# Shorter work for a batch's first tile in the second attention block, and a new order of TensorE's work where the first attention ends

## The diff under test

It does four things.

- Tile 6 (doubles 4 and 5 of the second block) leaves out side 0 everywhere, as tile 0 did before: scores, bias, exp and normalising go over 128 columns instead of 232, a head has one transpose instead of two, and one product with the values instead of two.
- At the end of the first attention the attend of double 6 stands ahead of the transposes of double 7, on PE and in ACT's order.
- The first hidden product's chunk (0, 0) stands ahead of the attend of double 7, and the others follow as (0,1), (0,2), (0,3), (1,0) to (1,3).
- The loop over blocks 0 and 1 of layer 1 is unrolled on PE and ACT; block 1 no longer waits for weights on PE.

```diff
+        def used_sides(ab, d):
+            return (1,) if (BT * ab + d // 2) % TPB == 0 else (0, 1)
+        def used_keys(ab, d, at=0):
+            return slice(at + (OLD if used_sides(ab, d) == (1,) else 0), at + KEYS)
...
-                        mm = pe.matmul(ps_w[:, h, KEYS * p:KEYS * (p + 1)], mine[:, KEYS:QK], mine[:, 0:KEYS], start=True, stop=True)
+                        mm = pe.matmul(ps_w[:, h, used_keys(ab, d, KEYS * p)], mine[:, KEYS:QK], mine[:, used_keys(ab, d)],
+                                       start=True, stop=True)
...
-                    for j in range(2):
+                    for j in used_sides(ab, i // 2):
                         rows, cols = (P, slice(0, P)) if j == 0 and i == 0 else (side_rows[j], side_cols[j])
                         mm = pe.transpose(ps_o[0:rows, (2 * h + j) * P:(2 * h + j + 1) * P],
...
-                        for j in range(2):
+                        for j in used_sides(ab, d):
...
-                                           probT[rows, p, (2 * h + j) * P:(2 * h + j + 1) * P], start=(j == 0), stop=(j == 1))
+                                           probT[rows, p, (2 * h + j) * P:(2 * h + j + 1) * P],
+                                           start=(j == used_sides(ab, d)[0]), stop=(j == 1))
...
             first_turn_prob(DOUBLES - 2)
+            first_attend(DOUBLES - 2)
             first_turn_prob(DOUBLES - 1)
-            first_attend(DOUBLES - 2)
+            first_hidden(0, 0)
             first_attend(DOUBLES - 1)
-            for m, kc in ((0, 0), (0, 1), (1, 0), (0, 2), (0, 3), (1, 1), (1, 2), (1, 3)):
+            for m, kc in ((0, 1), (0, 2), (0, 3), (1, 0), (1, 1), (1, 2), (1, 3)):
                 first_hidden(m, kc)
-            with pe.Fori(0, BLOCKS - 1) as blk:
-                run_block(0, blk, True, "block", True, False)
+            for blk in range(BLOCKS - 1):
+                run_block(0, blk, True, "block", blk == 0, False)
...
@@ ScalarE: the same columns in exp and in the copy of probT, and
             first_turn_prob(DOUBLES - 2)
+            first_attend(DOUBLES - 2)
             first_turn_prob(DOUBLES - 1)
-            first_attend(DOUBLES - 2)
             first_attend(DOUBLES - 1)
...
-            with act.Fori(0, BLOCKS - 1) as blk:
+            for blk in range(BLOCKS - 1):
...
@@ VectorE: the same columns in score and norm
-                        dve.tensor_tensor_reduce(out=part, in0=dist[:, at:at + KEYS], in1=part,
+                        dve.tensor_tensor_reduce(out=part, in0=dist[:, used_keys(ab, d, at)], in1=part,
```

More of the change, by code:

```diff
@@ L799, in exps @@
                     for p in range(2):
-                        part = ps_w[:, h, KEYS * p:KEYS * (p + 1)]
+                        part = ps_w[:, h, used_keys(ab, d, KEYS * p)]
                         act.activation(part, part, ACT.Exp, bias=negmax[:, 0, p, h:h + 1], scale=-1.0,
@@ L807, in turn_prob @@
                 act.wait_ge(attended, s - p)
-                act.activation(probT[:, p, :], ps_o[:, :], ACT.Copy).then_inc(probT_ready, 1)
+                cut = slice(used_sides(ab, i // 2)[0], 2)
+                act.activation(probT[:, p, :].rearrange("p (h j t) -> p h j t", h=2, j=2)[:, :, cut, :],
+                               ps_o[:, :].rearrange("p (h j t) -> p h j t", h=2, j=2)[:, :, cut, :],
+                               ACT.Copy).then_inc(probT_ready, 1)
             def attend(ab, d):
@@ L1067, in norm @@
                 dve.wait_ge(prob_turned, s - 2)
+                cut = used_keys(ab, d)
                 for h in range(2):
-                    dve.tensor_tensor(prob[:, d % 2, :, h, :], ps_w[:, h, 0:2 * KEYS].rearrange("p (a j) -> p a j", a=2),
-                                      rden[:, :, h].unsqueeze(2).to_broadcast([P, 2, KEYS]), ALU.mult).then_inc(prob_ready, 2)
+                    dve.tensor_tensor(prob[:, d % 2, :, h, cut], ps_w[:, h, 0:2 * KEYS].rearrange("p (a j) -> p a j", a=2)[:, :, cut],
+                                      rden[:, :, h].unsqueeze(2).to_broadcast([P, 2, cut.stop - cut.start]),
+                                      ALU.mult).then_inc(prob_ready, 2)
             def attend(ab, d):
```

## The program it belongs to

```python
# attention, q/k/v: batch 2, heads 8, 768 positions, head size 64; n_global = 8, n_local = 96
scores = q @ k.T / sqrt(64) - slope[head] * dist          # bias by distance
keep   = (key < 8) | (0 <= query - key < 96)              # 8 global keys, 96 recent ones
a      = softmax(where(keep, scores, -1e9))
x      = (a @ v) laid out as [1536 tokens, 512]
# layer 1: d_model 512, d_ff 2048
h = x @ w_in;  g = max(h, 0) + alpha * min(h, 0);  x = g @ w_out
# layer 2: the same sizes, other weights
h = x @ w_in2; g = (a0 + a1 h + a2 h^2 + a3 h^3) / (1 + |b0||h| + |b1|h^2 + 1e-6);  out = g @ w_out2
```

## Baseline

| | |
|---|---|
| time, median of 3 runs | 619.54 us (619.43 to 619.58) |
| time of the profiled execution | 619.12 us |
| its span in the profile | 617.4 us |
| PE busy | 602.4 us, 98% of the span |
| DVE, ACT, POOL busy | 421.4, 309.6, 291.0 us |
| share of PE in the chain that ended last | 95% |
| granted TensorE clock | 0.999 |

### Profiler output for the unedited kernel

The page is one execution under the profiler, slowest core; times in us unless marked ns, Lnnn a source line. Parts: engine busy times, 40 slices in busy tenths (PEclk is TensorE's granted clock), DMA queues, the critical chain, the costliest instruction groups (busy, mean ns, idle before and its releaser), DMA issues.

```text
span 617.4 us, 9076 instructions
## 1 busy us (share of the span) xinstructions
PE 602.4 (98%) x3048; PEld 488.0 (79%) x3048; DVE 421.4 (68%) x657; ACT 309.6 (50%) x661; POOL 291.0 (47%) x244
## 2 busy tenths in 40 slices
PE   5999999999999999999999999999999999999996
PEld 3777777778778777788888888888888888888884
DVE  6946655553655556374545599888779888599884
ACT  5933443432344344221110488666588666687662
POOL 3589375000000000004444598887578677487672
PEclk9999999999999999999999999999999999999999
DMA  7574343110121010013322300000010000100001
GB/s 242 176 266 135 110 143 117 42 57 2 41 65 41 17 34 18 9 60 102 104 78 95 101 1 1 1 1 1 12 57 0 0 0 0 68 2 0 2 0 71
DMA packets 24980, 35.05 MB, mean 57 GB/s; under 512 B 1904, under 2 KB 16496, under 8 KB 24944
## 3 DMA queue, kind: packets, MB, share of 16 engines
q1 hardware_dynamic: 24656, 34.34, 17.0%
q10 hardware_dynamic: 288, 0.26, 0.1%
HBM read 31.45 MB, written 3.15 MB: 56 GB/s over the span
## 4 chain that ended last, share of the span: by engine, by line
PE 95%; DVE 1%; ACT 1%; DMA 1%; POOL 1%; issue 1%; POOLq 0%; DVEq 0%; ACTq 0%
PE ps_h L642 31%; PE ps_y L675 22%; PE ps_y L677 20%; PE ps_o L642 5%; PE ps_s L642 5%; PE ps_o L613 3%; PE ps_w L587 3%; PE ps_o L600 2%; PE ps_y L531 1%; PE ps_h L546 1%; DMA keys<-in_qk 1%; PE ps_h L573 1%; PE ps_o L560 1%; DVE prob L1036 1%; PE ps_s L560 0%
## 5 line engine op out<-in xcount | busy, mean ns | idle before, releaser
L642 PE MATMUL ps_h<-xy_hi,win_hi 128*128 (+1 forms) x280 | 111.8, 399 | 0.0
L1300 POOL TENSOR_TENSOR win_lo<-stage,win_hi 128x1024 fp32r<-128x1024 f32 x8 | 19.2, 2399 | 194.8 <-DVE win_hi L1088 194.8
L642 PE MATMUL ps_h<-xy_hi,win_lo 128*128 (+1 forms) x280 | 109.2, 390 | 0.0
L642 PE MATMUL ps_h<-xy_lo,win_hi 128*128 (+1 forms) x280 | 109.1, 390 | 0.0
L1112 DVE RECIPROCAL ps_h<-denom 128x512 f32<-128x512 f32 x24 | 80.6, 3360 | 17.2 <-POOL denom L1307 16.7
L1307 POOL TENSOR_TENSOR denom<-denom,q_abs 128x512 f32<-128x512 f32 x48 | 62.5, 1303 | 62.6 <-ACT denom L842 62.6
L822 ACT ACTIVATE g_hi<-g 128x512 fp32r<-128x512 f32 x48 | 30.2, 630 | 100.9 <-PE ps_y L675 62.0
L675 PE MATMUL ps_y<-g_hi,wout_hi 128*128 128x512 f32 x192 | 77.4, 403 | 0.4 <-ACT g_hi L822 0.4
L1096 DVE TENSOR_SCALAR g<-ps_h,alpha_sb 128x512 f32<-128x512 f32 x48 | 36.0, 751 | 58.9 <-PE ps_h L642 55.2
L675 PE MATMUL ps_y<-g_hi,wout_lo 128*128 128x512 f32 x192 | 74.9, 390 | 0.0
L677 PE MATMUL ps_y<-wout_hi,g_hi 128*128 128x512 f32 x192 | 74.8, 390 | 0.0
(11 more groups left out here) (140 smaller groups left out, 1193.2 us busy)
## 6 DMA issues: line engine op xcount, KB each, us to landing
keys<-in_qk SPq DMA_DIRECT2D x22, 360.0 KB, 3.9
vv<-in_vt SPq DMA_DIRECT2D x22, 256.0 KB, 3.1
stage<-in_w_in SPq DMA_DIRECT2D x8, 512.0 KB, 3.5
stage<-in_w_out SPq DMA_DIRECT2D x8, 512.0 KB, 3.7
out<-xy_raw SPq DMA_DIRECT2D x11, 256.0 KB, 2.2
xy_raw<-in_w_in SPq DMA_DIRECT2D x4, 512.0 KB, 5.4
xy_raw<-in_w_out SPq DMA_DIRECT2D x4, 512.0 KB, 6.3
xy_raw_lo<-in_w_in SPq DMA_DIRECT2D x4, 512.0 KB, 4.4
```

What stands on the lines that cost most here:

```text
L642: mm = pe.matmul(place, w[:, kc, cut], x[:, blk, kc, :], start=(kc == 0 and n == 0), stop=(kc == KC - 1 and n == 2))
L1300: pool.tensor_tensor(lo, raw, rounded, ALU.subtract).then_inc(w_ready, 1)
```

## Timing with the edit

About level: a run takes 0.34% less time than it did.

The changed kernel took 616.97 us (median of 7 runs, 616.77 to 617.55), beside 619.28 us (618.96 to 619.58, 7 runs) for the kernel before. The ratio is 0.9966, 95% interval 0.9956 to 0.9976: 2.3 us or 0.34% faster.

A forecast was written before the change was run, and what follows sets the result against it. PE was taken to bound the kernel in both places. Tile 6's some 2.2 us and the new order's 0.2 us, with nothing from unrolling, sum to 2.4 us: 617.1 us, range 616.6 to 618.1.

The forecast's parts named there:

- PE time in tile 6 counts one for one: Between 149 and 258 us PE is busy for all 109.00 us, so PE time taken out comes off the end.
- The sizes of the three terms: Tile 6 on PE: transposes 0.88 us, attends 0.93, scores 0.4 to 0.6, together some 2.2 us.
- The new order gives 0.2 us: End of the first attention: earlier attend 6 and first hidden chunk; first output starts near 41.1 us, gain 0.2 us.
- The first gate 0.2 to 0.35 us earlier: Start: hidden products end near 41.15 us, so the gate the first output waits for is ready 0.2 to 0.35 us earlier.
- The unrolled loop: Loop over blocks 0 and 1 on PE and ACT: unrolling removes no gap that the trace shows.
- The case of 3 us of stalls: Strongest opposing case: unrolled PE code, some hundreds of instructions more, stalls on loading; 620.1 us; chance of slower 0.03.

## Review

### Why the prediction was right, and which of its terms was not

The forecast was 617.1 us, within 616.6 to 618.1, and faster by over 0.2% with a chance of 0.90; the kernel took 616.97 us, 0.34% faster. **The main cause is TensorE's time in tile 6**: the stretch that holds it went from 113.41 to 111.01 us, 2.40 us shorter. With tile 6's PE work in full again, and only its VectorE and ScalarE work short, the kernel took 619.39 us beside 619.32 for the kernel before (this run has the new order too, which costs 0.3 us; its stretch with tile 6 was 113.42 us long, as before). The new order at the end of the first attention was no part of the gain: it cost 0.3 us.

- **That PE time in tile 6 counts one for one: right.** The forecast showed it with a stretch from 149 to 258 us, "where tile 6 may lie", and tile 6 doesn't lie there: its steps on PE stand between 89 and 123 us. That the same holds where they stand is luck as far as the forecast goes. PE had no idle time between 45.7 and 160 us before (114.30 us busy of 114.30) and none after, and behind tile 6 the changed kernel stays 2.2 us ahead to the last matmul, 609.48 against 611.68 us.
- **The sizes of the three terms: right in sum.** Forecast were 0.88 us for transposes, 0.93 for attends, 0.4 to 0.6 for scores, which adds up to 2.2 to 2.4; the forecast went on with the lower end, 2.2, and 2.4 was measured. With the scores put back to full width the stretch was 0.71 us longer; with the transposes put back too, another 0.73; the attends give the other 0.97. The forecast read the spacing inside a group of matmuls. For attends that was good. Two transposes fewer free 0.18 us a step, not 0.22. The scores gave 0.35 us each, where 0.2 to 0.3 were expected: 8 passes came down from 0.096 us apart to about 0.052 (0.096 − 0.35 / 8), below the 0.06 to 0.07 that the forecast put in.
- **The new order gives 0.2 us: wrong in sign.** The attend of double 6 and the first chunk of the first hidden product, chunk (0,0), moved forward, and that product's four chunks came ahead of the second product's. The forecast was that the first gate would be ready 0.2 to 0.35 us earlier, and the first output product, which reads it and had waited 0.35 us for it, would start near 41.1 us instead of 41.34. (The first gate is the activation of the first hidden product.) It costs 0.30 us. The new order alone, on the kernel before, took 619.53 us beside 619.26, and lengthened the stretch from the transposes of double 6 to the first score of the second attention from 15.61 to 15.94 us; the old order put back into the changed kernel took 616.78 us beside 617.09, and the stretch was 15.61 us again. The forecast had the right chain and dated its links too early: chunk (0,0) at 34.25 us, chunk (0,2), the first that reads the inputs written last, at 37.05, the end of the hidden products at 41.15. They were 34.46, 37.54 and 41.75 (in an execution that was 0.11 us early). Three things had been left out. Chunk (0,0) waited for ScalarE's copy of the transposes, which frees the bank of PSUM (the memory that matmuls write) that it writes, and not for its input. The pace at a start and at a change is slower than inside a group: the chunk took 0.87 us to the next step (34.46 to 35.33) where 3 × 0.23 were counted, 0.08 us of it behind the wait and 0.09 at the change to the attend. And the attend of double 7, with a chunk behind it, took 1.07 us (35.33 to 36.40), where an attend with another attend behind it took 0.93. PE thus reached the last input chunk, at 37.54 us, with 6 matmuls of the hidden products issued and 18 to go; in the old order 9 were issued by 37.43.
- **The first gate 0.2 to 0.35 us earlier: it came 0.24 us later.** ScalarE's copy of it ended at 41.44 us instead of 41.20, since the first hidden product itself ended later. It was no longer what PE waited for, only because PE's last hidden matmul had slipped by 0.92 us (40.60 to 41.52). The old wait of 0.35 us went that way, at a price above it; about 0.2 us came back behind it, since the 18 matmuls from the first output product to the first score took 4.17 us instead of 4.39.
- **The order of the two products was the part worth having.** The old attends and transposes, with the first hidden product ahead of the second, took 616.37 and 616.47 us in two runs, 0.6 us under the changed kernel. The stretch from the transposes of double 6 to the first score was 14.86 and 14.90 us there, 0.7 us shorter than before; with the two moves on top, as in the changed kernel, it was 15.91. By these lengths the moves themselves cost 1.0 us, and the order of the products hid all but 0.3 of it; by the medians the moves cost 0.6 us. Without the moves the last input chunks are ready before PE asks for them, since nothing was put ahead of the attend of double 7.
- **The unrolled loop: nothing, as forecast.** With the loop over blocks 0 and 1 unrolled, and nothing else, the kernel took 619.43 us beside 619.32, with 23 packets of instructions loaded on one queue instead of 18. The case of 3 us of stalls did not occur.

The errors had opposite signs: tile 6 gave 0.2 us more than forecast and the start 0.5 us less, 0.3 us too little in all. That the forecast time is nevertheless only 0.13 us off is luck: the kernel before measured 0.26 us lower beside the changed one (619.28) than the 619.54 that the forecast subtracted from, and the medians differ by 2.3 us where the two lengths give 2.1, which is within what executions of one kernel differ by.

### What to carry to other kernels

Where an engine is busy without a break, work taken out of it counts one for one, and the same cut on engines with slack counts nothing; so price a skipped tile by the bound engine's spacing alone. Before moving a piece of work forward to fill a wait, find the last link of the chain at whose end the engine waits next, and see whether the moved piece stands ahead of that link; here it delayed the last attend by 1.35 us, and the free gain lay in the order of the work behind the chain. Try the parts of such a move apart, each beside a kernel that differs in it alone: the attend ahead cost 1.2 us by itself (618.02 beside 616.78), the chunk ahead 1.8 to 1.9 (618.27 beside 616.37 and 616.47), and a change of order that gave 0.4 us by itself (616.37 beside 616.78) kept a part of the cost of the two together out of sight.

### What the runs showed of the hardware that was not expected

- A VectorE subtraction with two inputs in SBUF, 0.69 us by itself, took up to 1.80 us when it became ready just after a GpSimd subtraction had begun, and at the end of the first attention it went from 1.75 us to 0.69 once GpSimd was made to wait. That moved the kernel's time by 0.6 us (618.02 to 617.41), through a gate that PE waited for. A shift of PE's work by some tenths of a microsecond decides which of the two engines is first. This is the exclusion that the Trainium skill, "SBUF — State Buffer", section "SBUF: two separate sides", describes. The traces agree with it roughly: 1.06 us more, where it gives an estimate of 1.2 to 1.4 us from the length of the GpSimd work.
- After a wait of 0.3 us PE doesn't resume its pace at once. From the first output product to the first score of the second attention, the same 18 matmuls took 4.17 us in the changed kernel and in the version with the old attends and the first hidden product ahead, which don't wait ahead of them, and 4.39 to 4.49 us in the kernel before, with the old order put back, and with the loop unrolled alone, which wait. Of that, 0.12 to 0.16 us lie in the first eight matmuls behind the wait (1.93 to 1.97 us instead of 1.81). The rest lies at and behind the next hidden matmul, near 44 us. In these runs it starts only 0.15 to 0.19 us behind the end of VectorE's second gate, which comes late because the remainder ahead of it took 1.2 us; in the changed kernel it starts 0.58 us behind it. With the attend of double 6 ahead and GpSimd held back, the remainder took 0.69 us, that second part was gone, and the 18 matmuls took 4.34 us behind a wait of 0.26 us. The first one after the wait is followed after 0.33 us, those behind it after 0.23 to 0.24, the others after 0.2275, all at a granted clock of 1.00. Timeline of PE with the old order put back:

```profile
41.08 0.50 PE L685 MATMUL ps_y<-g_hi,wout_hi 128*128 128x512 f32 x1 [0.26 <-ACT g_hi L835]
41.42 0.40 PE L685 MATMUL ps_y<-g_hi,wout_lo 128*128 128x512 f32 x1
41.66 0.40 PE L685 MATMUL ps_y<-g_hi,wout_hi 128*128 128x512 f32 x1
41.89 0.40 PE L685 MATMUL ps_y<-g_hi,wout_lo 128*128 128x512 f32 x1
```

and of the version with the old attends and the first hidden product ahead:

```profile
40.94 0.39 PE L685 MATMUL ps_y<-g_hi,wout_lo 128*128 128x512 f32 x1
41.16 0.39 PE L685 MATMUL ps_y<-g_hi,wout_hi 128*128 128x512 f32 x1
41.39 0.39 PE L685 MATMUL ps_y<-g_hi,wout_lo 128*128 128x512 f32 x1
```

So a wait of 0.26 to 0.35 us cost 0.12 to 0.17 us beyond its own length. Why the pace is uneven was not tried and stays open.
